# Linear attention, a mixture of four experts and a gated MLP: two groups of tiles instead of one

## The edit

- Visits go in two groups: tiles 0 and 1 through all four experts, then tiles 2 to 5 through all four, then the last group of six. There are 9 passes over weights instead of 5; each pass loads and splits its weights.
- Attention of tiles 2 to 5 comes in smaller doses: a part after 6 to 12 dense pieces instead of after 1 to 9.
- y of tiles 2 to 5 goes to `y_dram`, y of tiles 0 and 1 to `x_raw` and from there to `y_dram`. Each visit from the third on loads x raw (`x_reload`) and splits it anew; split x is no longer stored.
- x2 has one buffer instead of two, the weighted sums two of 128 x 512 instead of three, k_turn one instead of two.
- Level 1: k is scaled ahead (every second column), q after the first product. The diagonal has two buffers, is loaded earlier, and its parts stand at fixed levels. The splits of the first weights move into the beginning, and w34 is stored in eight pieces.

```diff
-    PIECES_AFTER = [{"prepare": 4, "level": 3, "turn_k": 2, "update": 1, "state": 8, "y": 2, "tile": 0}] * 2 + [
-        {"prepare": 5, "level": 4, "turn_k": 2, "update": 1, "state": 9, "y": 3, "tile": 0}] * (NT - 2)
+    PIECES_AFTER = [{"prepare": 4, "level": 3, "turn_k": 2, "update": 1, "state": 8, "y": 2, "tile": 6}] * 2 + [
+        {"prepare": 9, "level": 8, "turn_k": 6, "update": 6, "state": 12, "y": 8, "tile": 8}] * (NT - 2)
+    GROUPS = (range(0, 2), range(2, NT))
+    DIRECT = len(GROUPS[0])
+    PASSES = [(g, tiles) for tiles in GROUPS for g in range(E)] + [(E, range(NT))]
+    VISITS = [(g, t) for g, tiles in PASSES for t in tiles]
...
-            k_turn = [sb_in(first_part_only, f"k_turn{i}", [P, NP, NC, ROWS]) for i in range(NHALF)]
+            k_turn = sb_in(first_part_only, "k_turn", [P, NP, NC, ROWS])
...
         def unit_parts(t, p0, p1, steps):
...
             for li in range(NL):
                 steps.append(("level", t, p0, p1, li))
+                if p0 == 0:
+                    for c in {3: (0, 1), 5: (2, 3)}.get(li, ()):
+                        steps.append(("diag_mult", t, c))
+                    if li == 4:
+                        for c in (0, 1):
+                            steps.append(("diag_sum", t, c))
+                            steps.append(("diag_load", t, c + 2))
...
         def second_part(steps, att):
...
-                if ft == 0 and NT <= u + 1 < E * NT:
-                    steps.append(("x_load", u + 1))
+                if ft == 2 and 1 <= u <= E * NT:
+                    steps.append(("x2_store", u - 1))
                 if ft == 3:
...
+                    if DIRECT <= u + 1 < U_ALL:
+                        next_g, next_t = VISITS[u + 1]
+                        while next_g == 0 and ("y_out", next_t, NHALF - 1) not in steps:
+                            run(att)
+                        steps.append(("x_reload", u + 1))
+                if ft == 4 and 0 < g < E:
+                    steps.append(("x2_load", u))
+                if ft in (4, 5, 6) and DIRECT <= u + 1 < U_ALL:
+                    steps.append(("x_split", u + 1, ft - 4))
+                while ft == FT - 1 and u + 1 < DIRECT and ("x_split", u + 1, KT - 1) not in steps:
+                    run(att)
...
         def dve_program(eng):
...
                 if what == "prepare":
...
-                    q = q_of(t)[0:ROWS, p0:p1, :]
-                    eng.tensor_tensor(q, q, f_of(t)[0:ROWS, p0:p1, :], ALU.mult).then_inc(q_prepared[lane(p0)], 1)
+                    K, f = halves(k_of(t), p0, p1, 2), halves(f_of(t), p0, p1, 2)
+                    eng.tensor_tensor(K[:, :, 0, 0], K[:, :, 0, 0], f[:, :, 1, 0], ALU.mult).then_inc(k_prepared[lane(p0)], 1)
```

More of the change, by code:

```diff
@@ L63, in build @@
     Y_PIECES = 5
-    PIECES_AFTER = [{"prepare": 4, "level": 3, "turn_k": 2, "update": 1, "state": 8, "y": 2, "tile": 0}] * 2 + [
-        {"prepare": 5, "level": 4, "turn_k": 2, "update": 1, "state": 9, "y": 3, "tile": 0}] * (NT - 2)
+    PIECES_AFTER = [{"prepare": 4, "level": 3, "turn_k": 2, "update": 1, "state": 8, "y": 2, "tile": 6}] * 2 + [
[4 more added lines that the diff above has]
+    VISITS = [(g, t) for g, tiles in PASSES for t in tiles]
+    PASS_OF = [i for i, (g, tiles) in enumerate(PASSES) for t in tiles]
+    BEGUN = [u for u, (g, t) in enumerate(VISITS) if g == 0]
+    ADDED = [u for u, (g, t) in enumerate(VISITS) if 0 < g < E]
     TILES = ((0, 0), (1, 1), (0, 1), (1, 0))
@@ L117, in build @@
             yT = [sb_in(first_part_only, f"yT{i}", [P, NP, TN]) for i in range(NHALF)]
-            qn_sb = sb_in(first_part_only, "qn_sb", [P, DM])
-            kn_sb = sb_in(first_part_only, "kn_sb", [P, DM])
+            qn_sb = [sb_in(first_part_only, f"qn_sb{i}", [P, DM]) for i in range(2)]
+            kn_sb = [sb_in(first_part_only, f"kn_sb{i}", [P, DM]) for i in range(2)]
             diag = sb_in(first_part_only, "diag", [P, PAIRS, NC, 2])
@@ L123, in build @@
         h_f = sb("h_f", [P, NF, TN])
-        weighted = sb("weighted", [P, KT, TN])
+        out_sb = sb("out_sb", [P, KT, TN])
         probs_dram = nc.dram_tensor("probs_dram", (E, N), F32).ap()
-        x_dram = [nc.dram_tensor(f"x_dram_{p}", (NT, P, KT, TN), F32).ap() for p in ("hi", "lo")]
+        y_dram = nc.dram_tensor("y_dram", (NT, P, KT, TN), F32).ap()
         x2_dram = nc.dram_tensor("x2_dram", (NT, P, KT, TN), F32).ap()
@@ L134, in build, with first_visit @@
         banks = ring + hps
-        def x2(u):
-            return x2_all[:, u % 2, :, :]
+        def first_visit(i):
+            return PASS_OF.index(i)
         def units_of(t):
@@ L145, in unit_parts @@
         def unit_parts(t, p0, p1, steps):
+            halves_here = range(p0 // NP, p1 // NP)
             steps.append(("prepare", t, p0, p1))
@@ L154, in unit_parts @@
                 yield "turn_k"
-            for h in halves_here:
                 steps.append(("update", t, h))
                 if h == halves_here[-1]:
+                    if p0 == 0:
+                        for c in (2, 3):
+                            steps.append(("diag_sum", t, c))
+                            if t + 1 < NT:
+                                steps.append(("diag_load", t + 1, c - 2))
                     steps.append(("state", t, p0, p1))
@@ L163, in unit_parts @@
                 steps.append(("y_out", t, h))
-                if h == NHALF - 1 and t + 1 < NT:
-                    steps.append(("keep_state", t))
+                if h == NHALF - 1:
+                    if t < DIRECT:
+                        steps.append(("x_store", t))
+                    if t + 1 < NT:
+                        steps.append(("keep_state", t))
                     if t + 2 < NT:
@@ L169, in unit_parts @@
                 yield "tile" if h == NHALF - 1 else "y"
[L171 to L181, removed]
         def attention(steps):
-            later = []
-            part = 0
+            later, part = [], 0
             for t in range(NT):
                 waiting, live, age = units_of(t), [], 0
-                diags = diag_parts(t, steps)
                 steps.append(("v_load", t))
@@ L204, in attention @@
                         part += 1
-                        if did == "y":
+                        if t < DIRECT and did == "y":
                             later.append((part + 1, [("x_split", t, 0)]))
-                        elif did == "tile":
+                        elif t < DIRECT and did == "tile":
                             later.append((part + 1, [("x_split", t, 1), ("x_split", t, 2)]))
-                            later.append((part + 2, [("x_store", t)]))
                         yield t, did
-            for _, what in later:
-                steps.extend(what)
-                yield NT - 1, "end"
         def first_weights(steps):
-            for piece in range(SPLITS):
-                steps.append(("half_split", 0, piece))
             for ft in range(FT):
@@ L222, in first_weights @@
                 steps.append(("w34_out", ft))
+                steps.append(("w34_store", ft))
                 if ft + NW < FT:
                     steps.append(("w3_load", ft + NW))
-            steps.append(("w34_store",))
         def run(work):
@@ L232, in first_part @@
             for step in count():
-                if step == 2:
+                if step == 1:
+                    steps.append(("diag_load", 0, 0))
+                    steps.append(("diag_load", 0, 1))
                     steps.append(("half_load", 0, 0))
                     steps.append(("half_load", 0, 1))
-                if step == 8:
+                if step in (9, 12):
+                    steps.append(("unit_load", 1, step // 12))
+                if step == 14:
                     steps.append(("probs_load",))
[L238 to L241, removed]
+                if step in (10, 12, 14, 16):
+                    steps.append(("half_split", 0, step // 2 - 5))
+                if step == 17:
+                    steps.append(("half_load", 1, 0))
+                    steps.append(("half_load", 1, 1))
                     steps.append(("probs_norm",))
                 run(att)
-                if step >= 3:
+                if step >= 4:
                     run(weights)
-                if step >= 6 and step % 2:
                     run(weights)
@@ L290, in second_part @@
                     continue
-                if ft == 0 and NT <= u + 1 < E * NT:
-                    steps.append(("x_load", u + 1))
+                if ft == 2 and 1 <= u <= E * NT:
+                    steps.append(("x2_store", u - 1))
                 if ft == 3:
-                    if 1 <= u <= E * NT:
-                        steps.append(("x2_store", u - 1))
-                    if 1 <= u + 1 < E * NT:
+                    if u + 1 < E * NT:
                         steps.append(("p_load", u + 1))
[L298 to L304, removed]
+                    if DIRECT <= u + 1 < U_ALL:
[9 more added lines that the diff above has]
```

(118 more changed lines are left out.)

136 lines of the change are left out of this document (68 added, 68 removed).

## What the kernel has to compute

```python
for t in range(S):                      # attention with a decaying state
    state = f[:, :, t, :, None] * state + np.einsum('bhd,bhe->bhde', k[:, :, t], v[:, :, t])
    y[:, :, t] = np.einsum('bhd,bhde->bhe', q[:, :, t], state)
...
for e in range(E):                      # 4 experts, 384 -> 1024 -> 384, on 3072 tokens
    h = np.maximum(x @ w1[e], 0.0)
    out += p[:, e:e + 1] * (h @ w2[e])
...
h = (x @ w1) * (x @ w2) @ w3            # gated MLP
out = h @ w_out
```

## The kernel as it stood

| what | value |
|---|---|
| median of 3 | 1416.73 us (1411.72 to 1417.3) |
| profiled execution | 1419.35 us, span 1417.6 us |
| TensorE (PE) busy | 1308.1 us, 92% |
| VectorE (DVE) busy | 490.5 us, 35% |
| ScalarE (ACT) busy | 283.5 us, 20% |
| GpSimd (POOL) busy | 233.0 us, 16% |
| hardware DMA queue | 146.79 MB, 31.5% of 16 engines |
| chain that ended last | PE 79%, DVE 8%, DMA 5%, SP queue 4% |

### One profiled run, no edit

The page is one execution under the profiler, slowest core; times in us unless marked ns, Lnnn a source line. Parts: engine busy times, 40 slices in busy tenths (PEclk is TensorE's granted clock), DMA queues, the critical chain, the costliest instruction groups (busy, mean ns, idle before and its releaser), DMA issues.

```text
span 1417.6 us, 26031 instructions
## 1 busy us (share of the span) xinstructions
PE 1308.1 (92%) x11824; PEld 1064.7 (75%) x11824; DVE 490.5 (35%) x677; ACT 283.5 (20%) x469; POOL 233.0 (16%) x187
## 2 busy tenths in 40 slices
PE   2888869687888999999999999999999999999999
PEld 1556657575767788888888888888888888888887
DVE  3755556554656422222222222222222222222222
ACT  1031312112130322111131111222111322222221
POOL 1303110110101022111151111333111520011000
PEclk9998979798888999999999999999999999999999
DMA  9527261615222335223343222354222211101100
GB/s 259 147 75 257 82 186 44 189 54 152 88 63 80 101 119 205 97 97 114 111 166 137 97 97 97 119 208 141 97 97 75 71 40 45 45 0 45 46 23 23
DMA packets 55551, 148.46 MB, mean 105 GB/s; under 512 B 6096, under 2 KB 25680, under 8 KB 55312
## 3 DMA queue, kind: packets, MB, share of 16 engines
q1 hardware_dynamic: 55440, 146.79, 31.5%
HBM read 107.40 MB, written 34.65 MB: 100 GB/s over the span
## 4 chain that ended last, share of the span: by engine, by line
PE 79%; DVE 8%; DMA 5%; SPq 4%; issue 2%; ACT 1%; POOL 1%; DVEq 0%; POOLq 0%; ACTq 0%
PE hps L934 11%; PE acc L934 11%; PE acc L935 10%; PE hps L936 10%; PE hps L935 10%; PE acc L936 10%; PE ring L957 4%; DMA kn_sb<-kn_in 4%; PE ring L936 2%; PE ring L935 2%; PE ring L934 2%; DVE fqk L782 2%; PE acc L1029 1%; SPq L552 1%; DVE faded L817 1%
## 5 line engine op out<-in xcount | busy, mean ns | idle before, releaser
L892 DVE SCALAR_TENSOR_TENSOR h_lo<-hps,h_hi 128x512 fp32r<-128x512 f32 x192 | 132.2, 690 | 495.3 <-ACT h_hi L759 495.3
L934 PE MATMUL hps<-x_hi,w_half_hi 128*128 128x512 f32 x720 | 289.7, 402 | 0.7 <-DVE h_lo L892 0.5
L936 PE MATMUL hps<-x_hi,w_half_lo 128*128 128x512 f32 x720 | 285.2, 396 | 0.0
L935 PE MATMUL hps<-x_lo,w_half_hi 128*128 128x512 f32 x720 | 285.0, 396 | 0.0
L759 ACT ACTIVATE h_hi<-hps 128x512 fp32r<-128x512 f32 x192 | 114.6, 598 | 704.3 <-PE hps L936 703.8
L934 PE MATMUL acc<-h_hi,w_half_hi 128*128 128x512 f32 x576 | 231.9, 403 | 2.2 <-DVE x L920 1.9
L935 PE MATMUL acc<-h_lo,w_half_hi 128*128 128x512 f32 x576 | 228.7, 397 | 0.0
L936 PE MATMUL acc<-h_hi,w_half_lo 128*128 128x512 f32 x576 | 227.9, 396 | 0.0
L934 PEld LDWEIGHTS hps<-x_hi,w_half_hi 128*128 128x128 f32 x720 | 137.7, 191 | 30.7 <-DVE h_lo L892 0.9
L936 PEld LDWEIGHTS hps<-x_hi,w_half_lo 128*128 128x128 f32 x720 | 138.0, 192 | 29.5
L935 PEld LDWEIGHTS hps<-x_lo,w_half_hi 128*128 128x128 f32 x720 | 138.0, 192 | 27.7
(11 more groups left out here) (80 smaller groups left out, 1154.8 us busy)
## 6 DMA issues: line engine op xcount, KB each, us to landing
x_dram<-x SPq DMA_DIRECT2D x24, 768.0 KB, 3.7
fqk<-att_in SPq DMA_DIRECT2D x36, 448.0 KB, 7.8
x_hi<-x_dram_hi SPq DMA_DIRECT2D x18, 768.0 KB, 4.3
x_lo<-x_dram_lo SPq DMA_DIRECT2D x18, 768.0 KB, 5.8
x<-x_dram SPq DMA_DIRECT2D x18, 768.0 KB, 4.3
raw<-w SPq DMA_DIRECT2D x16, 768.0 KB, 5.6
p_bc<-probs_dram SPq DMA_DIRECT2D x24, 256.0 KB, 4.5
v_sb<-v_in SPq DMA_DIRECT2D x6, 768.0 KB, 12.0
```

Of the source, the lines that this page charges most:

```text
L892: eng.scalar_tensor_tensor(lo[:, :], hps[s % 2][:, :], 0.0, hi[:, :].bitcast(F32), ALU.max, ALU.subtract).then_inc(h_lo_done, 1)
L934: eng.matmul(bank, l_hi, r_hi, start=start, stop=False)
L935: eng.matmul(bank, l_hi, r_lo, start=False, stop=False)
L936: return eng.matmul(bank, l_lo, r_hi, start=False, stop=stop)
```

## Measured

The kernel now needs 5.1% less time.

The changed kernel takes 1341.59 us (1341.59 to 1347.38, 3 runs) against 1416.73 us: ratio 0.9493, 95% interval 0.9443 to 0.9543. On another chip, beside the last experiment, it took 1337.26 us, ratio 0.9453 (0.9416 to 0.9490). The gain is 75 us where 111 were forecast; the time lies near the upper end of the range.

A forecast was written before the change was run, and what follows sets the result against it. The prediction took TensorE to bound the kernel: 1417 us less 154 lost gives a floor of 1263, plus some 20 for tile 1, some 30 for state chain, splits and clock, less about 7 at the start: 1306 us, range 1276 to 1350.

The forecast's parts named there:

- What bounds it: From 500 us on: TensorE alone, dense matmuls at 227 ns each, clock 1.00; nothing in the change shortens that work.
- What is lost, and why: Attention stretch, 86 to 500 us: about 154 us lost to loads of kn_sb, VectorE turns with too few dense matmuls between.
- The clock: Attention stretch: low clock of 0.86 to 0.87, a dense matmul taking 0.43 us; part of the 154 us, no own size.
- The floor of 1263 us: Whole kernel: 1417 us less the 154 us counted as lost between 86 and 500 us.
- the 6030 matmuls: Between 86 and 500 us: all matmuls besides 720 dense ones, taken as attention's at 16 ns, 96 us.
- The start: Beginning of the kernel: a gain of about 7 us.
- Tile 1 within visit 0: Visit 0: tile 1 must still end within it, some 20 us lost.
- The nine visits: Visits with tiles 2 to 5: VectorE's state chain, new splits of x before h_low, some low clock; some 30 us left.
- The way to slower: Weight reloads and splits stall ScalarE, GpSimd, DMA queue: some 15 us at each of 18 early visits, 1530 us; slower 0.04.

The follow-up runs named there:

- the last experiment: The changed kernel with VectorE's state chain of tiles 2 to 5 in three parts and the diagonal's select as a fourth: 1335.02 us, ratio 0.9418.

## Afterwards

### Why the prediction was right in direction and 36 us short

The main cause of the measured 75 us is that TensorE, which bounds the whole program, waits less and runs at a higher clock while attention is laid between the dense matmuls: its idle time fell from 109.5 to 61.0 us, and its busy time, for the same 11824 matmuls, from 1308.1 to 1278.8. Two parts of the change bring most of it: larger doses, which lay more dense matmuls between two steps of attention, and the new diagonal, loaded ahead into two buffers, so that GpSimd no longer stands at the head of a tile until kn_sb lands. With only the doses of attention of before put back the changed kernel took 1377.4 us; with only the old diagonal put back 1377.7 us; so either part gives about 36 us on top of the rest. TensorE's waits for the masked select of the levels, on which both act, fell from 28.8 us to 6.2; with the old diagonal back they are 25.8, up to 11.0 us for one tile. 0.9733 x 0.9733 = 0.947 would be the ratio of both together (0.945 to 0.949 measured); no run puts both back at once.

The forecast was 1417 us, less 154 lost while attention runs (the floor of 1263), plus 20 for tile 1 in visit 0, plus 30 for the nine visits of tiles 2 to 5, less 7 at the start: 1306.

- *What bounds it.* That dense matmuls alone set the time where attention is over held: 227 ns each before and after, at a granted clock of 1.00.
- *What is lost, and why.* The forecast named two things: tiles standing behind the load of kn_sb, and too few dense matmuls between VectorE's turns. Both held, each shown by itself. Putting the new diagonal alone into the kernel before gave 33 us.
- *The clock.* The forecast named it beside the idle time without a size. With the old doses, which bring many waits of up to 4.2 us, TensorE idles 17 us more and is busy 17 us longer. With the old diagonal, which brings a few waits of up to 16.1 us, it idles 29 us more and is busy 10 us longer. Stretches at 1.2 GHz follow such waits: after one of 6.35 us for h_lo a dense matmul took 0.43 us instead of 0.23. The Trainium skill, TensorE: Matmul & The Clock Gate, section "HAM oscillation — how this bites in real kernels", says that a wait for a DMA between two bursts of matmuls can make the next burst start at the lower clock; the trace agrees, here for a wait on VectorE.
- *The floor of 1263 us was too low by some 35 us: work was counted as loss.* Two terms were mis-sized. Of the 6030 matmuls taken for attention's small ones at 16 ns, 48 are products of w3 and w_out, which before the change still ran from 86 to 116 us. This window has them alone (length, PE busy, clock, DMA share, GB/s):

```profile
86.00:116.39 30.39, 18.24 (x48) 0.83 0.60 169
```

At the 0.37 us that each takes in the changed kernel they are worth 18 us, not 1. And 16 ns is the rate of one level only. In visits 1 to 9 of the changed kernel 442 us less 28.3 idle and 12.4 of clock (0.03 of 414 busy) are 401 us; 1380 dense matmuls at 227 ns are 313, which leaves 88 us for 4568 small ones, 19 ns. Eight transposes alone take 0.77 us. That is 18 us more on the small ones. The windows of the kernel before, from 86 to 500 us, could have shown it: 73 us idle, and for the clock 0.14 of 135 and 0.13 of 206 busy us, are 119 us, not 154.
- *The start* was put at 7 us and gave some 16. The first dense matmul of a visit comes at 93.08 us instead of 116.39, 23 us earlier behind the same matmuls; some 7 of these (the 30.4 us of the window above, less 18 for the products and 6 for 312 small matmuls) the floor had already cleared. The old diagonal takes 11 us of the 23 back (104.47 us). Which part of the change gives the other 12 is not shown: no run takes the new level 1 or the new order of the beginning alone.
- *Tile 1 within visit 0*, put at 20 us, lost some 15: 65 us with 56.9 busy and the clock at 0.88.
- *The nine visits*, put at 30 us, lost 41: 28.3 idle and 12.4 of clock.
- *The sum with these sizes:* 1306 + 17 + 18 - 9 - 5 + 11 = 1338 us, the span being 1339.8. So the mechanism was right; the sum came out low mainly by the floor, and the larger gain at the start hid part of that.
- *The way to slower*, 15 us of stalls for weights at each of 18 early visits, did not come. Nine passes of weights instead of five cost TensorE one wait of 0.2 us for a split; the SyncE queue's share of the chain fell from 4% to 0% and DMA's from 5% to 1%. The added loads did not even add bytes, as split x is no longer stored and loaded: 146.79 MB became 140.50.

The 28 us idle of the nine visits are 15.3 us for h_lo, 6.1 for the weighted sums and small waits. What stays open is what they and the clock would give back. Cutting VectorE's state chain in parts took the wait for h_lo from 15.3 us to 0.3 and the time by 2 us, not separable from none; moving the low part of x to GpSimd made the kernel no faster (1349.5 us); VectorE's steps that fade the state grew there from 471 to 614 ns. No single wait is left that is worth 10 us. The groups as such gave nothing measurable in the total: with groups and the new diagonal, but the old doses, the ratio was 0.9733, with the new diagonal alone 0.9767, intervals overlapping. With the groups, the new level 1 and the new order of the beginning the first dense matmul came 22 us earlier (92.20 against 113.79 us), and what follows it took 11 us longer. The groups' use is the room: by the order of visits, only as tiles 2 to 5 are not needed before the ninth visit can their attention be spread over nine. That is argued from the order; no run has the larger doses without the groups.

### What to carry to other kernels

When small dependent steps are laid between dense matmuls, ask how late their result may come, and move the deadline (here by running two tiles through all four experts first) rather than only the doses. Price a wait of TensorE as the idle time and the slower clock behind it: as much again for many short waits here (17 and 17 us), a third for a few long ones (29 and 10). Before a stretch's time is called lost, count what runs in it by line of the kernel, and price small matmuls from each of their kinds, transposes too. A load at the head of an in-order engine's list needs a buffer and an issue point a whole tile ahead: 11 us of it showed even under doubled doses.

### What the runs showed that was not expected

VectorE's subtraction for the low part of x, both operands in SBUF, takes 0.69 us alone and up to 5.32 us while GpSimd works on SBUF operands. The timelines of VectorE and of GpSimd in the changed kernel (start, length, engine, line, operation):

```profile
199.65 0.69 DVE L895 TENSOR_TENSOR x_lo<-x_raw,x_hi 128x512 fp32r<-128x512 f32 x1
...
205.84 5.32 DVE L895 TENSOR_TENSOR x_lo<-x_raw,x_hi 128x512 fp32r<-128x512 f32 x1
211.09 0.68 DVE L918 SCALAR_TENSOR_TENSOR h_lo<-hps,h_hi 128x512 fp32r<-128x512 f32 x1
```

```profile
205.01 2.00 POOL L659 TENSOR_TENSOR qn_sb<-qn_sb,kn_sb 128x384 f32<-128x384 f32 x2
206.96 3.66 POOL L677 TENSOR_TENSOR w_half_lo<-raw,w_half_hi 128x768 fp32r<-128x768 f32 x2
210.90 1.97 POOL L677 TENSOR_TENSOR w_half_lo<-raw,w_half_hi 128x768 fp32r<-128x768 f32 x1 [0.28 <-ACT w_half_hi L774]
```

It ends at 211.16 us, just behind GpSimd's first gap (210.62 to 210.90), after several of its instructions. h_lo, with one operand in PSUM, ran at 0.68 us while GpSimd was in a split from 210.90 us. The Trainium skill, SBUF — State Buffer, section "Who interferes with whom", says that a VectorE instruction with two SBUF inputs contends with a GpSimd instruction that reads SBUF, and that one with at most one such input, outside VectorE's 2-port modes, does not; the trace agrees with both. From 158 to 600 us it made x_lo 29 x (1.455 - 0.69) = 22 us longer, of which TensorE waited for 0.7.

The same collision can cost TensorE more in the state chain, whose steps take 0.36 us when alone. Two steps of one chain, the GpSimd splits beside them, and the wait of TensorE behind that chain:

```profile
227.09 1.89 DVE L844 TENSOR_TENSOR faded<-states,fqk 112x192 f32<-112x192 f32 x1
230.98 1.87 DVE L844 TENSOR_TENSOR faded<-states,fqk 112x192 f32<-112x192 f32 x1
```

```profile
226.73 2.03 POOL L677 TENSOR_TENSOR w_half_lo<-raw,w_half_hi 128x768 fp32r<-128x768 f32 x1 [3.33 <-ACT w_half_hi L774]
230.81 1.81 POOL L677 TENSOR_TENSOR w_half_lo<-raw,w_half_hi 128x768 fp32r<-128x768 f32 x1 [2.05 <-ACT w_half_hi L774]
```

```profile
237.77 0.79 PE L958 MATMUL hps<-x_hi,w_half_hi 128*128 128x512 f32 x1 [6.35 <-DVE h_lo L918]
```

About 3 us of this wait of 6.35 us come from the two steps. From 158 to 600 us the steps are some 5 us longer in all than at 0.36 us each.
